# A 12-pair recurrence with a triangular solve: VectorE takes the first five steps of every later solve, GpSimd the other twenty-five; new orders for turn and lead-in; no dummy products

### Which function is being tuned?

```python
state = zeros(B, H, D, D)
for t in range(S):
    y[:, :, t] = einsum('bhd,bhde->bhe', r[t], state)
    Sa = einsum('bhde,bhe->bhd', state, a[t])
    state = state * w[t][:, None, :] - outer(Sa, b[t]) + outer(v[t], k[t])
x = sigmoid(y @ w_gate) * (y @ w_val) @ w_out          # gated layer
out = max(x @ w1, x @ w2, x @ w3) @ m_out              # max layer
```

### Which lines change?

Three edits. First, in solves 1 to 5 DVE makes the steps 1 to 5 (in two parts, `first.0` with steps 1 to 3 and `first.1` with 4 and 5), right after it has transposed `lab`; POOL waits for their eleven instructions (semaphore `solve_v`) and makes the steps 6 to 30. Second, the forty dummy products ahead of the first `t1` go (36 others at the very start stay). Third, `TURN` and `LEAD` are written in new orders for all engines but POOL's turn, and SP issues its first transfers in a new order. The arithmetic is the same.

```diff
-EVEN, ODD = ("DVE lab", "POOL solve"), ("DVE inv",)
+EVEN, ODD = ("DVE lab", "DVE first", "POOL solve"), ("DVE inv",)
...
+BY_DVE = ((1, 4), (4, 6))
+N_DVE = 2 * 5 + 1
+N_POOL = N_SOLVE - N_DVE
...
             load_w(0)
+            load_kb(0)
             load_a(0)
-            load_kb(0)
             load_w(1)
...
             load_w(2)
+            load_rm(0, 0)
             load_kb(2)
             load_w(3)
+            load_v(0)
             load_a(2)
-            load_v(0)
+            load_v(1)
             load_kb(3)
...
-            for s in range(1 + part * count, 1 + part * count + count):
+            for s in range(first, end):
...
                     elif name == "solve":
                         pool.wait_ge(labt_done, k // 2 + 1)
-                        solve_block(pool, nc.gpsimd, k // 2 - 1, solve)
+                        pool.wait_ge(solve_v, N_DVE * (k // 2))
+                        solve_block(pool, nc.gpsimd, (k // 2 - 1) * N_POOL, solve, BY_DVE[1][1], C - 1)
...
-                if n == 0:
-                    for s in range(6, N_SOLVE, 6):
-                        pe.wait_ge(solve_0, s)
-                        keep_warm(4)
...
-                    dve.wait_ge(solve, n * N_SOLVE)
+                    dve.wait_ge(solve, n * N_POOL)
...
+                    elif name == "first":
+                        if x == 0:
+                            dve.wait_ge(labt_done, k // 2 + 1)
+                        first, end = BY_DVE[x]
+                        solve_block(dve, nc.vector, (k // 2 - 1) * N_DVE + (2 * first - 1 if x else 0), solve_v, first, end)
```

Of the tables one line shows the manner, the beginning of DVE's turn:

```diff
-    mask_a.0 mask_a.1 mask_a.2 mask_a.3 mask_a.4 mask_a.5 scale_y.2 lab.0 scan.0 mask_r.0 mask_r.1 scan.1 decay.0
+    mask_a.0 mask_a.1 scan.0 mask_a.2 mask_a.3 mask_a.4 mask_a.5 scale_y.2 lab.0 first.0 first.1 mask_r.0 mask_r.1
```

More of the change, by code:

```diff
@@ L51 @@
     "PE": """
-    vx.0 ty.2 ga.0 ga.1 vt.0 ga.2 ga.3 kb.0 ga.4 ga.5 ts.0 vx.1 ts.1 t1.0 gr.0 gr.1 t1.1 low.0 vt.1 vx.2 gr.2 y.0
-    low.1 t2.0 kb.1 gr.3 t1.2 t2.1 ty.0 vt.2 inc.0 kb.2 low.2 y.1 gr.4 gr.5 ty.1 inc.1 t2.2 ts.2 y.2 inc.2
+    vx.0 ga.0 ga.1 vx.1 vt.0 ga.2 ga.3 t1.0 ga.4 ga.5 ty.2 t1.1 low.0 vt.1 vx.2 gr.0 kb.0 gr.1 low.1 vt.2 t2.0 t1.2
+    gr.2 ts.0 y.0 ts.1 inc.0 ty.0 gr.3 kb.1 t2.1 low.2 ts.2 y.1 gr.4 gr.5 ty.1 inc.1 t2.2 kb.2 y.2 inc.2
     """,
     "DVE": """
-    mask_a.0 mask_a.1 mask_a.2 mask_a.3 mask_a.4 mask_a.5 scale_y.2 lab.0 scan.0 mask_r.0 mask_r.1 scan.1 decay.0
-    mask_r.2 mask_r.3 scale_y.0 scale_a.0 next.0 scale_kb.0 scale_y.1 mask_r.4 mask_r.5 next.1 scale_kb.1 next.2
-    inv.0
+    mask_a.0 mask_a.1 scan.0 mask_a.2 mask_a.3 mask_a.4 mask_a.5 scale_y.2 lab.0 first.0 first.1 mask_r.0 mask_r.1
+    scan.1 decay.0 mask_r.2 scale_y.0 mask_r.3 next.0 scale_a.0 scale_kb.0 mask_r.4 mask_r.5 scale_y.1 next.1
+    scale_kb.1 next.2 inv.0
     """,
     "ACT": """
-    b.0 am.2 vu.0 dm.0 kb.0 lab.5 state.0 b.1 u1.0 state.1 vu.1 b.2 low.0 u1.1 y.0 low.1 kb.1 u2.0 u1.2 vu.2 dm.1
-    kb.2 low.2 y.1 u2.1 dm.2 u2.2 am.0 y.2 am.1 state.2
+    dm.0 b.0 am.2 b.1 vu.0 u1.0 lab.5 low.0 vu.1 u1.1 b.2 kb.0 vu.2 u2.0 low.1 u1.2 state.0 y.0 state.1 kb.1
+    state.2 low.2 u2.1 y.1 dm.1 u2.2 dm.2 am.0 kb.2 am.1 y.2
     """,
@@ L74 @@
+    kb.1.0 kb.1.1 kb.1.2 kb.2.0 ga.2.0 ga.2.1 ga.2.2 kb.2.1 ga.2.3 ga.2.4 vx.0.1 ga.2.5 ga.3.0 ga.3.1 kb.2.2 ga.3.2
+    ga.3.3 ga.3.4 ga.3.5 vx.0.2 kb.3.0 t1.0.0 t1.0.1 low.0.0 low.0.1 t1.0.2 kb.3.1 t2.0.0 inc.0.0 t2.0.1 inc.0.1
+    low.0.2 kb.3.2 t2.0.2 inc.0.2
     """,
     "DVE": """
-    scan.0.0 scan.0.1 decay.0.0 scale_kb.0.0 scale_a.0.0 scale_kb.0.1 scan.1.0 mask_a.0.0 scan.1.1 mask_a.0.1
+    scan.0.0 scan.0.1 decay.0.0 scale_kb.0.0 scale_kb.0.1 scale_a.0.0 scan.1.0 scan.1.1 mask_a.0.0 mask_a.0.1
@@ L77 @@
     decay.1.0 mask_a.0.2 mask_a.0.3 scan.2.0 mask_a.0.4 mask_a.0.5 scan.2.1 mask_a.1.0 mask_a.1.1 decay.2.0
[L78 to L81, removed]
+    mask_a.1.2 mask_a.1.3 mask_a.1.4 scan.3.0 mask_a.1.5 scan.3.1 lab.0.0 decay.3.0 solve.0.0 mask_a.2.0 solve.0.1
@@ L82 @@
+    mask_a.2.1 solve.0.2 mask_a.2.2 solve.0.3 mask_a.2.3 mask_a.2.4 solve.0.4 mask_a.2.5 solve.0.5 mask_a.3.0
+    solve.0.6 mask_a.3.1 solve.0.7 mask_a.3.2 solve.0.8 mask_a.3.3 solve.0.9 mask_a.3.4 mask_a.3.5 inv.0.0 lab.2.0
+    first.2.0 first.2.1 scan.4.0 scan.4.1 next.0.0 decay.4.0 next.0.1 scale_a.4.0 scale_kb.4.0 scale_kb.4.1
+    next.0.2
     """,
     "ACT": """
-    am.0.0 kb.0.0 am.0.1 kb.0.1 am.0.2 am.1.0 am.1.1 am.1.2 lab.0.5 b.0.0 kb.0.2 kb.1.0 lab.1.5 kb.1.1 kb.1.2
-    am.2.0 am.2.1 am.2.2 b.0.1 am.3.0 kb.2.0 lab.2.5 kb.2.1 am.3.1 am.3.2 kb.2.2 b.0.2 kb.3.0 lab.3.5 u1.0.0
@@ L96 @@
            "DVE": {"mask_r": -1, "scale_y": -1, "mask_a": 3, "scan": 4, "decay": 4, "scale_a": 4, "scale_kb": 4,
[L97 removed]
+                   "lab": 2, "first": 2, "inv": 1},
            "ACT": {"vu": -1, "y": -1, "kb": 3, "lab": 3, "am": 4},
            "POOL": {"lab": 3, "solve": 2}}
[L100 removed]
+EVEN, ODD = ("DVE lab", "DVE first", "POOL solve"), ("DVE inv",)
 def steps(engine, turn):
@@ L384, in _, with solve_block @@
             sp.wait_ge(st_y[1], 16 * 5 * (PAIRS // 2))
-        def solve_block(eng, ops, n, done, part=0, parts=1):
-            count = (C - 2) // parts
-            at = [n * N_SOLVE + (2 * part * count + 1 if part else 0)]
+        def solve_block(eng, ops, counted, done, first, end):
+            at = [counted]
             def step(ins):
```

23 lines of the change are left out of this document (11 added, 12 removed).

### What did one profiled run look like?

One profiled execution on the slowest core, in us unless ns is written; L12 is line 12 of the kernel. 1 busy time (PEld: TensorE's weight loads), 2 busy tenths in 40 slices (PEclk: granted clock), 3 DMA queues, 4 the chain that ended last, 5 costly groups with the idle time before them and its releaser, 6 DMA issues. The chain is left out here.

```text
span 1087.9 us, 21705 instructions
## 1 busy us (share of the span) xinstructions
PE 1014.0 (93%) x8800; PEld 851.1 (78%) x8800; DVE 512.7 (47%) x789; ACT 418.4 (38%) x960; POOL 262.1 (24%) x452
## 2 busy tenths in 40 slices
PE   6657999999989986999999999999988999999998
...
GB/s 175 144 107 66 78 149 146 143 153 129 111 44 113 68 131 170 128 1 11 20 1 85 1 1 1 0 0 0 0 0 99 14 25 25 1 25 25 0 24 24
DMA packets 53248, 66.23 MB, mean 61 GB/s; under 512 B 19944, under 2 KB 40680, under 8 KB 53160
## 3 DMA queue, kind: packets, MB, share of 16 engines
...
## 5 line engine op out<-in xcount | busy, mean ns | idle before, releaser
L1259 DVE TENSOR_TENSOR hid<-gate,gbank 128x512 f32<-128x512 f32 x72 | 49.5, 688 | 204.4 <-ACT gate L1205 204.4
L990 PE MATMUL mbank<-x_hi,w_hi 128*128 128x512 f32 x324 | 127.7, 394 | 6.7 <-DVE w_lo L1444 6.7
L1205 ACT ACTIVATE gate<-gbank 128x512 f32<-128x512 f32 x72 | 43.1, 598 | 226.7 <-PE gbank L990 226.7
L990 PE MATMUL mbank<-x_hi,w_lo 128*128 128x512 f32 x324 | 127.0, 392 | 0.0
L409 POOL TENSOR_TENSOR lab<-lab,inv_step 128x30 f32<-128x30 f32 (+9 forms) x150 | 98.5, 657 | 11.8
L401 POOL TENSOR_TENSOR inv_step<-lab 128x30 f32<-128x30 f32 (+9 forms) x150 | 92.0, 613 | 25.6 <-DVE lab L776 14.2
L1461 DVE TENSOR_TENSOR hid<-hid,mbank 128x512 f32<-128x512 f32 x72 | 49.5, 687 | 97.2 <-PE mbank L990 94.1
L990 PE MATMUL gbank<-x_hi,g_hi 128*128 128x512 f32 x216 | 84.9, 393 | 8.0 <-DVE v_lo L1239 8.0
L642 PE MATMUL bank<-a_m,lent_w 120*128 120x192 f32 (+1 forms) x288 | 65.7, 379 | 27.3 <-DVE ak L759 20.6
L990 PE MATMUL mbank<-x_lo,w_hi 128*128 128x512 f32 x216 | 85.2, 394 | 0.0
L1160 PE MATMUL gbank<-h_hi,o_hi 128*128 128x512 f32 x216 | 84.1, 390 | 1.0 <-DVE h_lo L1265 1.0
...
## 6 DMA issues: line engine op xcount, KB each, us to landing
...
```

The lines of the kernel that those rows point to most:

```text
L990: last = mm(out, w, x, start=n == 0, stop=n == len(seq) - 1)
L1205: nc.scalar.activation(gate[:, m % 2, :], p_gate[m % 2][:, :], ACT.Sigmoid).then_inc(gate_done, 1)
L1259: nc.vector.tensor_tensor(hid[:, m % 2, :], gate[:, m % 2, :], p_val[m % 2][:, :], op=ALU.mult).then_inc(hid_done, 1)
```

### What were the times without the change?

| | |
|---|---|
| median of 3 runs | 1092.47 us (1089.7 to 1094.21) |
| profiled execution | 1089.61 us, span 1087.9 us |
| PE busy | 1014.0 us, 93% |
| DVE busy | 512.7 us, 47% |
| ACT busy | 418.4 us, 38% |
| POOL busy | 262.1 us, 24% |
| recurrence | 0 to 409.5 us of the span |
| two dense layers | 409.5 to 1087.9 us |

### What did the forecast say?

It took PE to bound odd turns and POOL's late solve the even ones. Terms -9.3 + 2 - 3.5 + 0.6 - 6.1 + 0.5 = -15.8 gave 1073.8 by the profiled execution, 1076.7 by the median; it said 1075, range 1067 to 1084.

### Did it help?

Faster: a run takes 1.3% less time than it did.

The changed kernel takes 1076.66 us, median of 4 runs (1073.69 to 1078.44); the kernel before, run beside it, 1091.09 (1088.85 to 1094.21). The ratio is 0.9868, with a 95% interval of 0.9838 to 0.9897: 14.4 us faster, where 1075 was predicted. The profiled execution took 1073.69, its span 1071.9; before, 1089.6 and 1087.9. So the spans are 16.0 apart and the executions 15.9; this profile is of the fastest of the four executions, and by the medians the gain is 1.5 less.

The account below looks back on a forecast made before the run.

Parts of the forecast that it names:

- dummies: End of lead-in: removing the forty dummy products from the path before the first `t1` gives -9.3 us (-9.8 to -8.5).
- lead-in ahead of solve 0: New orders and earlier load of `v` shorten DVE's waits before `solve.0.0`: -3.5 us (-1 to -5.5).
- chain of the first pair: First `t1` to turn 1: one more product-and-ACT-copy step before the first increment costs +2 us (0 to +4).
- turn 2: New PE wait at `gr.2` lengthens this turn from 26.17 to 26.8 us, +0.6.
- turns 4, 6, 8: Earlier end of POOL's solve shortens them from 87.71 to 81.6 us together: -6.1 (-9.5 to -1).
- odd turns: Turns 3, 5 and 7, PE's own length at about 26.07 us, were to stay unchanged.
- late turns and end: Turns 9 to 11: PE waits for ACT's copy, +0.3 us each, a little less at the end; +0.5 in all.
- rival that something else would come just then: Removing the dummies gains nothing, as PE waits for something they hid (copy `b`, `kb.3`): -6.5 us in all, 1083; chance 0.07.
- rival of a clock that stays down in turn 1: Without dummies the clock does not come up in turn 1; one whole turn at half clock gives 1098 us; chance 0.04.
- mechanism of the step: Even turns: DVE's part takes 2.85 us, POOL starts at T+14, takes 40.3; solve ends about when DVE is ready for `inv`.
- new wait stands at `gr.2`: Turns 2, 4, 6, 8: DVE's eleven instructions delay `mask_r.0`, so PE waits 0.7 us in each.
- only the lead-in pays: Rival: even turns stay at 28 to 29 us through DVE's load or interference; -11 in all, 1079; chance 0.17.

Follow-up runs that it names:

- e1: Kernel before with only the forty dummy products ahead of the first `t1` removed: 1081.44 us against 1090.36, ratio 0.9925.
- e2: Kernel before with only the split added (DVE makes steps 1 to 5 of solves 1 to 5), old orders, dummies kept: 1091.03 us, ratio 1.0011.
- e4: Changed kernel with the forty dummy products put back ahead of the first `t1`: 1088.72 us, ratio 0.9971 to the kernel before.
- e3: Changed kernel with every solve whole on POOL again, new orders and no dummies kept: 1078.34 us, ratio 0.9884 to the kernel before.
- e9: Changed kernel with ACT's copy `state.0` moved ahead of `u1.2` in the turn: 1075.72 us, ratio 0.9856 to the kernel before.
- e11: Changed kernel with DVE making three steps instead of five and `state.0` moved ahead of `u1.2`: 1075.39 us, ratio 0.9863 to the kernel before.

### Why was the prediction right, and where it was not?

Put one after another, the ratios give a ladder: dummies out 0.9925 (8.2 us), new lead-in 0.9903 (2.4 more), new turn 0.9884 (2.1), split 0.9868 (1.7). Only the first step is clear of its interval by itself; each of the other three is smaller than the interval of its difference (2.4 beside 3.4, 2.1 beside 2.6, 1.7 beside 3.7 us). The end minus the first step, 6.2 us, is clear of its 4.3.

| term | predicted | in the profile | what the runs add |
|---|---|---|---|
| dummies | -9.3 | with the next line: -13.2 to the first `t1` | -8.2 in the old orders, -11.2 in the new |
| lead-in ahead of solve 0 | -3.5 | `inv` ends 3.4 earlier | 1.7 to 3.4 earlier in eleven profiles |
| chain of the first pair | +2 | +1.1 | order 0.1 to 0.4, clock 0.8 to 1.05 |
| turn 2 | +0.6 | +1.2 | a stop of 0.84 without a releaser, 0.22 at `ts.1`; no wait at `gr.2` |
| turns 4, 6, 8 | -6.1 | -4.7 | split or new order: not told apart |
| odd turns | 0 | +0.3 each | `ts.1` waits for `state.0` |
| late turns and end | +0.5 | -0.4 | |
| sum | -15.8 | -16.0, with -0.85 in the dense layers and -0.1 in turn 1 | -14.4 by the medians |

**The dummies** were on the path for the reason given: in e1 the first `t1` began 0.2 behind `inv`. The forecast, clock included, of -9.3 fits e1 (-9.0 at turn 1, -8.2 by the median). Of the rival that something else would come just then 0.2 us is true: what PE does until `t1` is `kb.3.1`, whose wait for ACT's copy ends after 81.1 in both kernels. The rival of a clock that stays down in turn 1 has fallen: turn 1 took 28.54, 28.23 and 30.96 with the dummies (before, e2, e4) and between 27.9 and 30.7 without them.

**The lead-in ahead of solve 0** was right: solve 0 began at 44.44 instead of 48.52, and `inv` ended 3.4 earlier. Over the eleven profiles with the new lead-in (all but e1 and e2) `inv` ended between 78.6 and 80.2, so the first profile was at the good end.

**The chain** was mis-sized and for the wrong reason. I had charged +2 to an extra alternation with ACT. The new order costs 0.1 to 0.4 (e4 beside the kernel before and e2, the changed kernel beside e1); the rest of the +1.1 is the clock, which I had put into the dummies' term.

**The even turns.** The mechanism of the step held in its details: `inv` no longer waits long for POOL, DVE's part takes 2.86 (2.85 predicted), POOL needs 38.8 to 39.7 for the 25 steps of the solves that it begins in turns 2, 4 and 6 (40.3 predicted), and a new wait stands at `gr.2`. The step that failed is the one before it, that what the even turns lose is gained by shortening the late solve. e2 shortens it in the old order and gains nothing. e3 leaves it whole in the new order, has no wait in turn 4, where the order had already moved `ga.2` away, and is within its interval of the changed kernel. What shortening does gain shows in turn 6 alone, where the whole solve came 3.9 us late and PE waited 1.45; the medians don't show what that is worth. And the new wait was mis-sized: 0.7 predicted, 0.8 to 1.6 measured in seven of the eight even turns of the two profiles of this kernel, with a loss of clock behind it in turn 4 that I hadn't counted. So the rival "only the lead-in pays" was half right: with the lead-in alone the time is 1.0% down, with everything 1.3%.

**The odd turns** lost 0.3 each through an order that I had read over: `ts.1` now comes close behind ACT's copy of the state. e9 shows it, by taking it away.

The prediction's sum was thus nearer than its parts: the dummies with the lead-in gave 0.4 more than predicted and the chain cost 0.9 less; turns 2 to 8 gave 3.0 less, of which 1.0 are the odd ones; the late turns, the end and the dense layers gave 1.8 more. That the sum came within 0.2 in the profile is luck: parts that missed by up to 3 us cancelled, and the median gain of 14.4 is 1.4 below it.

What stays open: whether the split gains anything (e3's interval includes the changed kernel's ratio), how the 6.2 us beside the dummies divide over lead-in, turn and split, and why the lower clock follows some waits and not others. e9 and e11, the two lowest ratios, can't be told from the changed kernel.
